# Inverting 32-row blocks whole on VectorE in a chunked delta-rule attention, with keys loaded and multiplied first

### Which function is being tuned?

```python
def _attn_ref(q, k, v, beta):          # B=2, H=8, S=768, D=48, f32
    k_n = k / (norm(k, axis=-1) + 1e-06)
    state = zeros((B, H, D, D)); y = zeros_like(q)
    for t in range(S):
        kt, vt, bt = k_n[:, :, t], v[:, :, t], beta[:, :, t, None]
        y[:, :, t] = einsum('bhd,bhde->bhe', q[:, :, t], state)
        v_old = einsum('bhde,bhd->bhe', state, kt)
        state = state + bt[..., None] * einsum('bhd,bhe->bhde', kt, vt - v_old)
    return y

# reference(): x = y as [B, S, H*D]; x = _moe_ref(x); return _moe2_ref(x)
# _moe_ref:  logits = x @ w_gate; a token keeps the expert before it, or takes argmax(logits);
#            out = softmax(logits)[e] * (relu(x @ w1[e]) @ w2[e])      # E=8, D=384, F=1024
# _moe2_ref: h = relu(x @ w_in); conv over 3 tokens; (h * sigmoid(conv)) @ w_out
```

### What does the change do?

VectorE substitutes the 32-row blocks whole: 62 operations for two groups instead of 29, over the full 32x32 blocks and not over two 16x16 diagonals of them. z16, merged16, IZ, XT and the clearing of off-diagonal blocks are gone; z32 and o12 read DT and Dm, which VectorE transposes out of the substitution. Keys of groups 0 and 1 are loaded, turned and multiplied before any query. Eight steps are multiplied ahead of or in the first step of the recurrence, read_state(0) and out_state(0) are gone, and GpSimd has three buffers of weights and works through weights, keys and values in another order. The substitution of the later groups is spread over steps 1 to 3 and 4 to 6 in chunks.

```diff
-    SB = 16
     NBLK = P // BLK
-    NM, NK, NQ, NKB, NV = 4, 3, 2, 3, 3
+    NM, NKQ, NK, NQ, NKB, NV, NW = 4, 5, 3, 2, 3, 3, 3
     GR = 2
     UR = GR * U
     assert UR == BLK
-    NSUB = 1 + 2 * (SB - 2)
+
+    NSUB = 2 + 2 * (BLK - 2)
     NLOAD = B * GS
-    EARLY = 6
+    EARLY = 8
...
+        PAIR = (0, 3, 6, 0, 6, 3, 6, 6)
+        SLOT_Q = (1, 1, 1, 0)
+        FIRST = len(SLOT_Q)
+
+        Q_ORDER = (0, 3, 2, 1) + tuple(range(FIRST, NSTEP))
...
             load(sp, k, k_nat, s_lk, 0, 0, (0,))
+            load_k(1)
             load_q(0)
-            load_k(1)
             load_q(1)
-            load_v(0)
             load_k(2)
             load_q(2)
-            load_v(1)
             load_k(3)
             load_q(3)
-            load_v(2)
+            load_v(0)
+            load_v(1)
             load_k(4)
             load_q(4)
+            load_v(2)
...
-            def off_blocks(g):
-
-                pool.wait_ge(s_at, g // GR + 1)
-                m = Mf[:, g // GR % 2, g % GR * U:(g % GR + 1) * U]
-                pool.tensor_tensor(m, m, off[:].unsqueeze(1).to_broadcast([P, U, BLK]), ALU.mult).then_inc(s_off, 1)
-
             weights(0)
+            weighted_keys(0)
             weights(1)
-            weighted_keys(0)
+            weighted_keys(1)
             weighted_values(0)
-            off_blocks(0)
-            off_blocks(1)
-            weighted_keys(1)
+            weights(2)
+            weights(3)
             weighted_values(1)
-            weights(2)
             weighted_keys(2)
-            weights(3)
+            weights(4)
             weighted_values(2)
-            off_blocks(2)
-            off_blocks(3)
+            weights(5)
             weighted_keys(3)
-            weights(4)
             weighted_values(3)
-            weights(5)
             weighted_keys(4)
             weighted_values(4)
-            off_blocks(4)
-            off_blocks(5)
             weighted_keys(5)
...
-                x, a = diagonal(x_blk), diagonal(a_blk)
+                x, a = square(x_blk), square(a_blk)
                 for op in range(subs_done[0], subs_done[0] + count):
                     p, i = divmod(op, NSUB)
                     if i == 0:
                         dve.wait_ge(s_at, p + 1)
-                        dve.wait_ge(s_cst, NCST)
                         if p:
                             dve.wait_ge(s_dt, 2 * p)
-                        dve.tensor_tensor(x, a, eye16[:].unsqueeze(1).to_broadcast([P, 2, SB, SB]),
-                                          ALU.add).then_inc(s_sub, 1)
+                        dve.tensor_copy(x, a).then_inc(s_sub, 1)
                         continue
-                    j, ni = (i + 1) // 2, SB - 1 - (i + 1) // 2
                     dve.wait_ge(s_sub, op)
-                    if i % 2:
-                        dve.tensor_tensor(upd[:, :, 0:j, 0:ni],
-                                          a[:, :, j, j + 1:SB].unsqueeze(2).to_broadcast([P, 2, j, ni]),
-                                          x[:, :, 0:j, j:j + 1].to_broadcast([P, 2, j, ni]),
-                                          ALU.mult).then_inc(s_sub, 1)
+                    if i == 1:
+                        ones = x_blk[:].rearrange("p (s w) -> p s w", w=BLK + 1)[:, :, 0:1]
+                        dve.memset(ones, 1.0).then_inc(s_sub, 1)
+                        continue
+                    j, ni = i // 2, BLK - 1 - i // 2
+                    u = upd[:, 0:j * ni].rearrange("p (j n) -> p j n", n=ni)
+                    if i % 2 == 0:
+                        dve.tensor_tensor(u, a[:, j:j + 1, j + 1:BLK].to_broadcast([P, j, ni]),
+                                          x[:, 0:j, j:j + 1].to_broadcast([P, j, ni]), ALU.mult).then_inc(s_sub, 1)
                     else:
-                        dve.tensor_tensor(x[:, :, 0:j, j + 1:SB], x[:, :, 0:j, j + 1:SB], upd[:, :, 0:j, 0:ni],
-                                          ALU.add).then_inc(s_sub, 1)
+                        dve.tensor_tensor(x[:, 0:j, j + 1:BLK], x[:, 0:j, j + 1:BLK], u, ALU.add).then_inc(s_sub, 1)
                 subs_done[0] += count
...
+                if n == 0:
+
+                    dve.tensor_scalar(r_sb[:], vh, -1.0, None, ALU.mult).then_inc(s_r, 1)
+                    return
+                dve.wait_ge(s_ks, n)
+                dve.tensor_tensor(heads(r_sb[:]), two(0), heads(vh), ALU.subtract).then_inc(s_r, 1)
...
-            mask(0)
-            mask(1)
+            mask_k(0)
+            mask_k(1)
             fold(0)
-            mask(2)
-            mask(3)
+            mask_k(2)
+            mask_k(3)
             fold(1)
             to_units(0)
             substitute(NSUB)
             from_units(0)
             norms_a(2)
             norms_b(2)
-            one_plus(0)
-            mask(4)
-            mask(5)
-            fold(2)
+            mask_q(0)
+            mask_q(3)
+            r_step(0)
+            mask_q(2)
+            mask_q(1)
             norms_a(3)
             norms_b(3)
-            AFTER_R = {2: 9, 6: 9}
-            AFTER_S = {1: 10, 2: 10, 5: 10, 6: 10}
+            mask_k(4)
+            mask_q(4)
+            mask_k(5)
+            mask_q(5)
+            fold(2)
+
+            SUB_R = {1: 4, 2: 14, 3: 16, 5: 13, 6: 13}
+            SUB_S = {1: 14, 2: 14, 4: 12, 5: 12, 6: 12}
             for n in range(NSTEP):
-                g, st = divmod(n, GS)
-                late = EARLY + n
-                r_step(n)
-                if st == 1 and g + 1 < NG:
-                    one_plus(g + 1)
-                if n in (0, 3):
-                    norms_a(4 + n // 3)
-                    norms_b(4 + n // 3)
-                if late < NSTEP:
-                    mask(late)
-                    if late % GS == 1:
-                        fold(late // GS)
-                    if late % (GS * GR) == GS * GR - 1:
-                        to_units(late // (GS * GR))
-                substitute(AFTER_R.get(n, 0))
+                late = EARLY + n - 1
+                if n:
+                    r_step(n)
+                    if n == 1:
+                        mask_k(EARLY - 1)
+                        mask_q(EARLY - 1)
+                        fold(3)
+                    if late < NSTEP:
+                        mask_k(late)
+                        mask_q(late)
+                        if late % GS == 1:
+                            fold(late // GS)
+                    if n == 1:
+                        to_units(1)
+                    if late == NSTEP - 1:
+                        to_units(2)
+                    substitute(SUB_R.get(n, 0))
+                    if n == 3:
+                        from_units(1)
+                    if n == 7:
+                        from_units(2)
                 s_step(n)
-                substitute(AFTER_S.get(n, 0))
-                if n in (2, 6):
-                    from_units((n + 2) // 4)
+                if n == 0:
+                    mask_k(EARLY - 2)
+                    mask_q(EARLY - 2)
+                if n < 2:
+                    norms_a(4 + n)
+                    norms_b(4 + n)
+                substitute(SUB_S.get(n, 0))
...
-            def z16(g):
-                if g % GR == 0:
...
-            def merged16(g):
...
+                                          kq[row[r], n, c0:c1, m, tok[b]], start=True, stop=True)
+                return o
+
+            def both_products(n):
+                products(n, 0, 2, 0).then_inc(s_gr, 1)
+
+            def z32(g):
+                pe.wait_ge(s_dt, 2 * (g // GR) + 1)
                 for u in range(U):
                     for b in range(B):
...
+                        o = pe.matmul(blocks(bank_z(g))[quad[2 * b + 1], u], M[quad[2 * b], g % NM, u, BLK:STEP],
+                                      DT[quad[2 * b], g % GR * U + u], start=True, stop=True)
+                o.then_inc(s_z32, 1)
+
+            def o12(g):
+                pe.wait_ge(s_z32c, g + 1)
+                pe.wait_ge(s_dt, 2 * (g // GR + 1))
                 for u in range(U):
                     for b in range(B):
...
+                        o = pe.matmul(blocks(BO)[quad[2 * b], u], Z32[quad[2 * b + 1], u],
+                                      Dm[quad[2 * b + 1], g % GR * U + u], start=True, stop=True)
                 o.then_inc(s_o12, 1)
...
+            for n in range(FIRST):
+                if n >= 2:
+                    pe.wait_ge(s_kc, n - 1)
+                turn_k(n)
+            pe.wait_ge(s_bc, 1)
+            for n in range(FIRST):
+                if n == 2:
+
+                    pe.wait_ge(s_warm, 2)
+                if n == 3:
+                    pe.wait_ge(s_gM, 1)
+                products(n, 0, 1, 0).then_inc(s_gr, 1)
+            for n in range(FIRST):
+                if n < 2:
+                    pe.wait_ge(s_kc, n + 3)
+                else:
+                    pe.wait_ge(s_qc, n - 1)
+                turn_q(n)
+            for n in range(FIRST):
```

(141 more changed lines are left out.)

247 lines of the change are left out of this document (85 added, 162 removed).

### What did one profiled run look like?

The page is one execution under the profiler, slowest core; times in us unless marked ns, Lnnn a source line. Parts: engine busy times, 40 slices in busy tenths (PEclk is TensorE's granted clock), DMA queues, the critical chain, the costliest instruction groups (busy, mean ns, idle before and its releaser), DMA issues.

```text
span 612.0 us, 16957 instructions
## 1 busy us (share of the span) xinstructions
PE 506.9 (83%) x7052; PEld 464.1 (76%) x7052; DVE 366.9 (60%) x540; ACT 286.5 (47%) x463; POOL 97.8 (16%) x132
## 2 busy tenths in 40 slices
PE   6728789787979898300899999999998789999897
PEld 5627678676869887200698998999988679999896
DVE  4593356424460110580699999999996257867474
ACT  3303223131313131520699999999896135443434
POOL 4332231030500000085001101111010430000000
PEclk9776665568555575555799999999999889999899
DMA  7743510101000000643656557655210230000202
GB/s 131 132 78 88 214 30 3 26 6 29 4 3 3 4 3 2 207 154 130 231 206 193 181 194 256 231 192 167 78 40 26 78 90 1 1 0 2 78 0 79
DMA packets 60834, 54.66 MB, mean 89 GB/s; under 512 B 41155, under 2 KB 54339, under 8 KB 60774
## 3 DMA queue, kind: packets, MB, share of 16 engines
q1 hardware_dynamic: 55750, 41.37, 22.8%
q0 software_dynamic: 3968, 12.19, 6.0%
q10 hardware_dynamic: 1056, 0.20, 0.2%
HBM read 76.16 MB, written 12.19 MB: 144 GB/s over the span
## 4 chain that ended last, share of the span: by engine, by line
PE 44%; DVE 3%; issue 2%; ACT 2%; DMA 1%; POOL 0%; DVEq 0%; ACTq 0%; POOLq 0%
PE ps L1423 4%; PE ps L1425 4%; PE ps L1424 4%; PE ps L1440 4%; PE ps L1442 4%; PE ps L1441 4%; PE ps L1700 3%; PE ps L1698 3%; PE ps L1699 3%; PE ps L1711 2%; PE ps L1432 2%; PE ps L1713 2%; PE ps L1712 2%; PE ps L1413 1%; PE ps L1686 1%
## 5 line engine op out<-in xcount | busy, mean ns | idle before, releaser
L1381 DVE TENSOR_TENSOR w2l<-raw,w2h 128x768 fp32r<-128x768 f32 x76 | 67.7, 952 | 6.6 <-ACT w2h L1324 6.6
L1381 DVE TENSOR_TENSOR w1l<-raw,w1h 128x1024 fp32r<-128x1024 f32 x54 | 62.9, 1219 | 3.3 <-ACT w1h L1324 1.2
L1324 ACT CAST w2h<-raw 128x768 fp32r<-128x768 f32 x76 | 58.4, 849 | 0.4 <-DMA raw<-in_moe_w_dram 0.2
L1324 ACT CAST w1h<-raw 128x1024 fp32r<-128x1024 f32 x54 | 53.5, 1066 | 0.8 <-DMA raw<-in_moe_w_dram 0.7
L1440 PE MATMUL ps<-w2h,hh 128*128 128x384 f32 x152 | 52.3, 344 | 1.8 <-DVE hl L1386 1.8
L1442 PE MATMUL ps<-w2h,hl 128*128 128x384 f32 x152 | 50.9, 335 | 0.0
L1441 PE MATMUL ps<-w2l,hh 128*128 128x384 f32 x152 | 50.8, 334 | 0.0
L1423 PE MATMUL ps<-w1h,xh 128*128 128x512 f32 x114 | 47.4, 416 | 1.6 <-DVE xl L1373 1.6
L1425 PE MATMUL ps<-w1h,xl 128*128 128x512 f32 x114 | 45.5, 399 | 0.0
L1424 PE MATMUL ps<-w1l,xh 128*128 128x512 f32 x114 | 45.2, 396 | 0.0
L1561 ACT ACTIVATE h<-ps 128x384 f32<-128x384 f32 x32 | 15.6, 491 | 54.5 <-PE ps L1700 54.5
(11 more groups left out here) (215 smaller groups left out, 1190.7 us busy)
## 6 DMA issues: line engine op xcount, KB each, us to landing
raw<-in_moe_w_dram SPq DMA_DIRECT2D x57, 512.0 KB
raw<-in_moe_w_dram SPq DMA_DIRECT2D x76, 384.0 KB
x_sorted<-zeros SPq DMA_DIRECT2D x1, 3648.0 KB, 13.3
x_all<-x_sorted POOLq DMA_DIRECT2D x19, 192.0 KB, 2.9
y_sorted<-x_all POOLq DMA_DIRECT2D x19, 192.0 KB, 2.2
q_nat<-in_q_dram SPq DMA_DIRECT2D x24, 96.0 KB, 3.1
v_nat<-in_v_dram SPq DMA_DIRECT2D x24, 96.0 KB, 2.9
out_dram<-res SPq DMA_DIRECT2D x12, 192.0 KB, 2.0
```

The source lines that it names most:

```text
L1324: act.copy(hi(par), raw).then_inc(s_wh, 1)
L1381: dve.tensor_tensor(lo(par), raw, hi(par).bitcast(F32), ALU.subtract).then_inc(s_wl, 1)
```

### How fast was the old version?

| | |
|---|---|
| median of 3 runs | 615.26 us (609.35 to 618.71) |
| profiled execution | 613.57 us, span 612.0 us |
| 0 to 240 us of the span (attention) | PE busy 192.06, DVE 99.27, ACT 59.38, POOL 45.53 us; mean granted clock 0.64 |
| 100 to 115 us | PE busy 11.57 of 15 us at clock 0.50, DVE 9.15 |
| 190 to 205 us | PE busy 14.16 of 15 us at clock 0.50, DVE 1.55 |
| 240 to 300 us (router, first weights) | PE busy 17.88 us |
| 300 to 400 us | PE busy 99.39 us at clock 1.00 |

### What did the forecast say?

TensorE, at half its clock, was taken to bound the attention stage. 27 us of products, 2 of waits and 8 at the start, less 15 given back, make 22 us: 615 becomes 593 us, range 583 to 605.

### Did it help?

The kernel now needs 6.8% less time.

| | before | after |
|---|---|---|
| median | 614.88 us (609.35 to 618.71) | 572.38 us (568.77 to 574.01) |
| ratio | | 0.9317, 95% interval 0.9213 to 0.9422 |
| profiled execution, span | 612.0 us | 567.1 us |
| first w_mul starts at | 64.97 us | 57.00 us |
| last w_mul starts at | 233.98 us | 191.49 us |

The kernel is 42.5 us faster where 22 us were predicted. The profiled executions, 44.9 us apart, say where: 8.0 us came before the recurrence, 34.5 us within it, 4.9 us behind the last w_mul, and 2.5 us were lost in the stages that follow.

What follows compares the result with a forecast made beforehand.

Steps and rivals of the forecast that it cites:

- The direction: Whole kernel: faster by over 2%, chance 0.8; within 2%, 0.15; slower by over 2%, 0.05.
- the start: Before the recurrence: no 5.77 us stand before the fourth mask, longer substitution; first w_mul near 57 us instead of 65.
- the price on VectorE: Recurrence: two later substitutions put some 14 operations, 5 to 6 us, between r_step and s_step and again after.
- the saving on TensorE: Recurrence, five later groups: without z16 and merged16 about 27 us of products and 2 us of waits leave the path.
- What is given back: Recurrence: longer later substitutions and small VectorE operations meeting GpSimd cost 12 to 15 us together.
- The strongest way to the other side: Steps 1 to 7: later substitutions cost 35 us each instead of 22, VectorE limits; 630 us, slower by over 2% 0.05.

### Why was the prediction wrong in size?

The direction, the start and the price on VectorE were right. What failed is the saving on TensorE. The prediction let the products of z16 and merged16, the joins from 16 to 32 rows, leave the path with their busy time, "about 27 us of products and 2 us of waits". Three profiles of each kernel give 49.0 us in its place, within the recurrence (the stretch from the first w_mul to the last): 36.2 us less busy time, 5.9 us less of the waits that the profile calls issue, in which the engine waits for nothing that the profile shows, and 6.9 us less of waits for VectorE.

- Main cause of the gain: the joins. With these products alone cut out of the kernel before, the recurrence went from 169.0 to 134.3 us, 34.7 us, with a sixteenth of them still there. Busy time fell by 27.0 us and the issue waits by 8.1 us, from 11.0 to 2.9. Small products put back into the kernel after brought those waits from 3.3 to 19.6 us and the time from 572.4 to 602.2 us; large products, 18.6 us of them against 23.3 us of small ones, brought neither. So 27 us was right for the joins' own products, and the issue waits were put at nothing: the profile before named 5.1 us of them on the three lines of the joins, and those on the lines of kept products were not counted with them.
- Waits for other engines. VectorE's Dm, the transposed blocks that z16 waited for, had come late by 5.3 us, and IZ, which merged16 reads, by 2.6 us. After the change 1.0 us for DT is left. This is 6.9 us, of which 2 were counted. Cutting the joins' products alone left these waits in place (5.3 and 2.9 us), so they belong to the rest of the change.
- Busy time beyond the joins, the largest part of the miss. TensorE was busy 36.2 us less in the mean of three profiles, and 27 of them were forecast. The other 9.2 us lie in the kept products, which ran shorter (out_mul, the output's product with w, by 8%: 267 ns against 289) at a mean granted clock of 0.62 against 0.56. Some of this is chance, as the end of the stage moves by up to 7 us between runs of one kernel, and its clock with it. Whether the joins had a part in it is not shown: with them cut from the kernel before out_mul took 272 ns, and with small products put back into the kernel after it took 262 ns in one profile and 292 in another. Why the clock is higher after the change stays open.
- Behind the last w_mul another 3.7 us went, which the prediction did not count. About 1 us of it is out_state(11), a product of the last step that now stands ahead of that w_mul.
- What is given back. The prediction took 12 to 15 us for the longer substitutions and GpSimd beside them. TensorE's waits for r_sb, the right-hand side that VectorE makes for each w_mul, rose by 14.0 us in the mean of three profiles, and with the later substitutions left out the recurrence was 15.9 us shorter. Right, though not all of it was substitution by itself: 7.93 us was VectorE standing for ScalarE's squares of group 5, with a stretch of substitution still to do behind them, and with the squares moved ahead the kernel took 564.2 us.
- The start. The first w_mul was put at 57 us and came at 57.0. Its reason was that a query load held up the fourth mask and is now queued behind the keys. The load was found rightly: TensorE had stood 2.46 us for it, the queries of step 4, ahead of the products of step 3. But the load still comes as late, and TensorE still stands 2.27 us for it; with all loads back in their old order the first w_mul came at 56.2 us. What changed is TensorE's own order, in which the products of the first four steps now stand ahead of that wait. That order was not put back by itself.
- The strongest way to the other side, VectorE as the limit from step 1 to 7 with substitutions of 35 us, came true only in steps 1 to 3: there VectorE worked from 76 to 110 us without a wait for another engine, in the kernel with the squares moved. From step 4 on TensorE set the pace again, with waits for r_sb of under 1 us.

In the mean of three profiles each: 8.1 us before the recurrence; within it 36.2 us of busy time, 5.9 us of issue waits and 6.9 us for Dm and IZ, less 14.0 us for r_sb and 0.5 us of small ones, 34.5 us in all; 3.7 us behind the last w_mul; and 1.3 us lost after the stage. That makes 45.0 us. Against the 22 us of the forecast it is 23 us more: 9.2 of busy time, 5.9 of issue waits, 4.9 for Dm and IZ and 3.7 at the end, with small differences in the other terms.

### What carries over to other kernels?

Price small matrix products by what vanishes when they are cut out, not by their busy time alone: here 34.7 us went where 27.0 us were busy. Count the waits named issue on all lines near them, also on those that stay. When work moves to an engine with slack, read its timeline in program order, for one early wait on a third engine (here 7.93 us for squares) holds up everything behind it. Let GpSimd's tensor work run beside VectorE's one-input transposes and not beside its many short two-input operations: in a kernel with the squares moved ahead this shortened the step from w_mul(1) to w_mul(2) from 18.8 to 16.5 us.

### What did the runs show of the hardware?

- Issue waits depend on the instructions of a stretch and on the transfers beside it. With 1600 records of 32x32 products added to the recurrence they rose from 3.3 to 19.6 us, with 120 records of 128x128 to 4.8. Moving a store of 3.6 MB of zeros away took one such wait from 3.3 to 0.5 us. Number alone does not set them: with 4278 records in the recurrence they were 11.0 us, with 4320 others 19.6. The page of the profile counts 50 instruction packets of 0.82 MB in all before and 35 of 0.57 MB after, 16 KB each. The Trainium skill, "Runtime: NRT & Kernel Launch", Instruction fetch mechanics, gives refills in blocks of 16 KiB, which agrees, and calls the cost of crossing a block mostly hidden; here 7.6 to 11.0 us of issue waits stood in the recurrence before, which does not agree if those waits are such refills, and no row names them so.
- Adding 60 useless products of 128x128 cost nothing: they took 18.6 us, the mean granted clock of the recurrence rose from 0.64 to 0.75, nearer to the level of 2.4 GHz, and the kernel took 570.7 us against 572.4. With 66 of them, six in every step from 1 on, the clock was 0.79, and the kernel took 569.8 us where the same kernel without them took 564.2.
- Short two-input VectorE operations that start beside a GpSimd operation were held until that one was done. Operations of 0.24, 0.24 and 0.27 us took 1.83, 1.40 and 1.42 us, and each ended 0.1 us after the GpSimd operation that it had met; 32x32 transposes of 1.90 and 1.97 us took 1.94 and 2.03.
